# Overlapping the two halves of a chunked linear attention, with its keys by time read back from DRAM

## The chip, the cores and the metric

One core of a Trainium2 chip runs the whole program. The metric is device time in microseconds (us) of one execution; the kernel before takes 1208.92 us (median of 3 runs, 1207.57 to 1208.93).

## The reference

Three parts follow one another. The change touches the first alone, a gated linear recurrence for 4 x 8 heads, 768 steps and head size 48:

```python
scale = np.minimum(mag, 0.999) / (mag + 1e-06)          # mag = |a|
for t in range(S):
    new_re = ar * S_re - ai * S_im                      # ar, ai = scaled a at t, one per row d
    new_im = ar * S_im + ai * S_re
    S_re, S_im = new_re + outer(k[t], v[t]), new_im
    y[t] = q[t] @ S_re
```

Then a routed mixture of experts (3072 tokens, 8 experts) and a dense two-layer block; both are the same in both kernels.

## The kernel before

The function is `attention`. The 32 heads are worked in two groups of 16, in a loop `Fori(0, GROUPS)` on each engine. Within a group the sequence is cut into 8 chunks of 96 steps; 16 heads x 8 chunks fill the 128 partitions. Each group passes two stages.

The first stage goes through the 96 steps of all chunks at once, in 8 pieces of 12 steps. VectorE (DVE) forms the running product of a (`cumulate`, L400 to L411, three small instructions a step, each dependent on the one before). Between these, in numbered slots (two a step, `beside`), it places other work: |a|^2 of the next piece (`mag2`, L313), the norm of the piece before (`norm`, L342), q and k scaled by the running product (`scale_kq`, L356 to L369), and the next piece's a (`normalise`, L320 to L334). ScalarE (ACT) makes squares (L220, L243), logarithms and exponentials (`norm_recip` L249 to L251, `roots` L227 to L238), and copies the transposed q and k out of PSUM (L260). TensorE (PE) transposes the 24 blocks of a piece (L498) into four PSUM banks.

The second stage takes the group's 8 chunks in turn: scores K^T Q (L517), the transposes of K back to time order (L525, copied by ACT into `KB`, L286), the products K V for the state (L535), the outputs from masked scores and state (L549, L551), and a rotation of the state by the chunk's end decay, for which PE swaps halves (L558, state split into a high and a low part in fp32r). DVE masks scores (L441), adds the product to the state (`grown`, L453), and turns it (L461 to L470). ACT copies y and sends it to DRAM (L298, L301).

Every engine works in order and waits on semaphores; nothing reorders the work. A float32 matmul shows as two instructions in the trace, a transpose as one. The second group starts when the first has ended, since transposed q and k, the temporaries and PSUM are shared.

Of the kernel before, what the change touches and what calls it, by code (L numbers as in the profile page):

```python
# [5 lines left out]
F32 = mybir.dt.float32  # L6
F32R = mybir.dt.float32r
# [5 lines left out]
P = 128  # L13
# [27 lines left out]
def attention(nc, q, k, v, a_re, a_im, x_dram, decayed, mem, parts, psum, sem):  # L41

# [8 lines left out]
    NQ = NH // QUAD  # L51
    BG = B // GROUPS
    assert NH * NC == P and D2 <= P and CHUNK <= P
# [3 lines left out]
    xv = x_dram.rearrange("(b c t) n -> c t b n", b=B, t=CHUNK)  # L57

    A = mem("a", 2 * AB * W).rearrange("p (c a w) -> p c a w", c=2, a=AB)
    Q, K = (mem(n, 2 * W).rearrange("p (a w) -> p a w", a=2) for n in ("q", "k"))  # L60
    cum = mem("cumulative", 2 * PIECE * D2).rearrange("p (a l c d) -> p a l c d", a=2, l=PIECE, c=2)
    qs = mem("q_scaled", 2 * PIECE * D2).rearrange("p (a l c d) -> p a l c d", a=2, l=PIECE, c=2)
    ks = mem("k_scaled", 2 * PIECE * D2).rearrange("p (a l c d) -> p a l c d", a=2, l=PIECE, c=2)
    temps = mem("elementwise", 10 * W)
    squared = temps[:, 0:2 * W].rearrange("p (c w) -> p c w", c=2)
    sqr, sqi, m2, r0, r2, e, u, n2, w0, z = (temps[:, i * W:(i + 1) * W] for i in range(10))
    csq = mem("cumulative_squares", PIECE * D2)
    product = mem("step_product", 2 * D2).rearrange("p (m c d) -> p m c d", m=2, c=2)
    QT = mem("q_transposed", NH * S)[:D2].rearrange("p (h c l) -> p h c l", h=NH, c=NC)
    KT = mem("k_transposed", NH * S)[:D2].rearrange("p (h c l) -> p h c l", h=NH, c=NC)  # L70
    QTn, KTn = (t.rearrange("p h c l -> p (h c) l") for t in (QT, KT))
# [5 lines left out]

    assert 2 * NH * D <= 10 * W
    grown, turned = (temps[:D2, i * NH * D:(i + 1) * NH * D].rearrange("p (h e) -> p h e", h=NH) for i in range(2))

    high, low, swap = parts
    AT = mem("scores_masked", NH * CHUNK)[:CHUNK].rearrange("p (u h t) -> p u h t", u=NQ, h=QUAD)
    KB = mem("k_by_time", NH * D2)[:CHUNK].rearrange("p (u h d) -> p u h d", u=NQ, h=QUAD)
# [6 lines left out]
    swap_f = mem("swap", D2)[:D2]  # L90
    causal = mem("causal", CHUNK)[:CHUNK]

    psT = psum[0:4]
    psA = [psum[n][:CHUNK, 0:QUAD * CHUNK].rearrange("p (h t) -> p h t", h=QUAD) for n in (0, 1)]
    psK = [psum[n][:CHUNK, 0:QUAD * D2].rearrange("p (h d) -> p h d", h=QUAD) for n in (2, 3)]
    HB = NH // 2
# [6 lines left out]
    s_kqload = [sem("kq_loaded_even"), sem("kq_loaded_odd")]  # L103
    s_vload = [sem("values_loaded_even"), sem("values_loaded_odd")]
# [4 lines left out]
    s_scale = sem("scale_ready")  # L109
    s_cum = sem("cumulative_ready")  # L110
# [7 lines left out]
    s_ET = sem("ends_copied")  # L118
    s_qk = sem("scores_ready")
    s_mask = sem("scores_masked_ready")  # L120
    s_kt = sem("k_by_time_ready")
    s_kb = sem("k_by_time_copied")
# [4 lines left out]
    s_gh = sem("state_grown_high")  # L127
    s_gl = sem("state_grown_low")
    s_sw = sem("swapped_ready")
    s_st = sem("state_ready")  # L130
# [6 lines left out]

    DVE_STEPS = NP * (7 + 2 * PIECE - 1) + 2 * (NC - 1)  # L140

    MAG2_SLOT, NORM_SLOT, SCALE_SLOTS, NORMALISE_SLOTS = 0, 4, (6, 8, 10, 12, 14), (15, 17, 18, 20, 22)
    NORMALISE, SCALE = len(NORMALISE_SLOTS), len(SCALE_SLOTS)
    assert max(SCALE_SLOTS + NORMALISE_SLOTS) < 2 * PIECE - 1
    TR = 2 * NB * NP + 1

    with nc.Block() as block:
        @block.gpsimd
        def _(pool):
# [3 lines left out]
            nc.gpsimd.memset(swap_f, 0.0)  # L153
            nc.gpsimd.memset(causal, 1.0)
# [5 lines left out]

            nc.gpsimd.affine_select(out=swap_f, in_=swap_f, compare_op=ALU.not_equal, fill=1.0, base=-D,
                                    pattern=[[-1, D2]], channel_multiplier=1).then_inc(s_pool, 1)
            pool.wait_ge(s_pool, 2)
            nc.gpsimd.affine_select(out=swap_f, in_=swap_f, compare_op=ALU.not_equal, fill=-1.0, base=D,
                                    pattern=[[-1, D2]], channel_multiplier=1).then_inc(s_pool, 1)
            pool.wait_ge(s_pool, 3)
            nc.gpsimd.tensor_copy(swap, swap_f).then_inc(s_const, 1)

# [3 lines left out]
            with pool.Fori(0, GROUPS) as g:  # L172
                def load_values(c):

                    pool.wait_ge(s_y, g * 2 * NC + 2 * (c - 1) + START if c >= 2 else g * 2 * (NC + c - 1) + START)
                    pool.dma_start(V[:, c % 2], vv[bass.ds(g * NH, NH), c].rearrange("n t e -> t n e")).then_inc(s_vload[c % 2], 16)

                load_values(0)
                load_values(1)
                for c in range(2, NC):  # L180
                    load_values(c)

        @block.sync
        def _(sp):
            with sp.Fori(0, GROUPS) as g:
                def load_a(s):

                    sp.wait_ge(s_cum, g * NP + max(s - AB + 1, 0) + START)
                    for c, src in enumerate((arv, aiv)):
                        sp.dma_start(A[:, c, s % AB], src[bass.ds(g * P, P), s * W:(s + 1) * W]).then_inc(s_aload[s % AB], 16)  # L190

                def load_kq(s):

                    sp.wait_ge(s_kq, g * NP + max(s - 1, 0) + START)
                    for tile, src in ((K, kv), (Q, qv)):
                        sp.dma_start(tile[:, s % 2], src[bass.ds(g * P, P), s * W:(s + 1) * W]).then_inc(s_kqload[s % 2], 16)

                for s in range(AB):
                    load_a(s)
                for s in range(NP):  # L200
                    load_kq(s)
                    if s + AB < NP:
                        load_a(s + AB)

        @block.scalar
        def _(act):
            nc.scalar.preload_act_table_set("natural_log_exp_and_others")
            act.sem_inc(s_yc, START)
            act.sem_inc(s_kb, START)
            act.sem_inc(s_xs, START)  # L210

            act.wait_ge(s_const, 1)
            with act.Fori(0, GROUPS) as g:
                steps = counter(g * 6 * NP)

                def squares(s):
                    act.wait_ge(s_aload[s % AB], g * len(range(s % AB, NP, AB)) * 32 + 32 * (s // AB + 1))

                    act.wait_ge(s_m2, g * NP + s + START)
                    nc.scalar.activation(squared, A[:, :, s % AB], ACT.Square).then_inc(s_asq, 1)  # L220

                def roots(s):

                    act.wait_ge(s_m2, g * NP + s + 1 + START)

                    act.wait_ge(s_scale, g * NP + s + START)
                    nc.scalar.activation(e, m2, ACT.Ln).then_inc(s_act, 1)  # L227
                    act.wait_ge(s_act, steps(1))
                    nc.scalar.activation(r0, e, ACT.Exp, scale=-0.5).then_inc(s_act, 1)
                    nc.scalar.activation(e, e, ACT.Exp, scale=0.5).then_inc(s_act, 1)  # L230
                    act.wait_ge(s_act, steps(1))
                    nc.scalar.activation(r2, r0, ACT.Square)
                    act.wait_ge(s_act, steps(1))
                    nc.scalar.activation(e, e, ACT.Ln, bias=epsilon).then_inc(s_act, 1)
                    act.wait_ge(s_act, steps(1))
                    nc.scalar.activation(e, e, ACT.Exp, scale=-1.0).then_inc(s_act, 1)
                    act.wait_ge(s_act, steps(1))
                    nc.scalar.activation(e, e, ACT.Copy, scale=-1e-6, bias=1.0).then_inc(s_rs, 1)  # L238

                def cum_squares(s):  # L240
                    act.wait_ge(s_cum, g * NP + s + 1 + START)
                    act.wait_ge(s_norm, g * NP + s + START)
                    nc.scalar.activation(csq, cum[:, s % 2].rearrange("p l c d -> p (l c d)"),  # L243
                                         ACT.Square).then_inc(s_csq, 1)

                def norm_recip(s):
                    act.wait_ge(s_norm, g * NP + s + 1 + START)
                    act.wait_ge(s_kq, g * NP + s + START)
                    nc.scalar.activation(w0, n2, ACT.Ln).then_inc(s_act, 1)  # L249
                    act.wait_ge(s_act, steps(1))  # L250
                    nc.scalar.activation(w0, w0, ACT.Exp, scale=-1.0).then_inc(s_nrec, 1)  # L251

                def copy_transposes(s):
                    for j in range(2 * NB):
                        n = 2 * NB * s + j
                        act.wait_ge(s_tr, g * TR + n + 1 + START)
                        l0 = s * PIECE + (j % NB) * TPB
                        out = (QTn if j < NB else KTn)[:, :, l0:l0 + TPB]
                        src = psT[n % 4][:D2].rearrange("p (l n) -> p n l", l=TPB)
                        nc.scalar.copy(out, src).then_inc(s_ev, 1)  # L260

                squares(0)
                roots(0)
                squares(1)
                for s in range(NP + 2):

                    if 1 <= s <= NP:
# [1227 lines left out]
```

## Time and profile before

| | |
|---|---|
| profiled execution / its span | 1208.13 us / 1206.6 us |
| attention, first group: pieces / chunks | 16 to 158.5 / 158.5 to 260 us |
| attention, second group: pieces / chunks | 274.9 to 417.5 / 417.5 to 519.4 us |
| busy: PE, DVE, ACT | 898.2, 585.9, 405.0 us |
| mean granted TensorE clock (1 is 2.4 GHz, 0.5 is 1.2 GHz) | 0.883 |

Busy shares are means over very different stretches; the table of stretches in rows 1 is the one to read.

### The profile page before, as it was taken

What the parts mean: (1) busy time and instruction counts of PE and PEld (TensorE: products, weight loads), DVE (VectorE), ACT (ScalarE), POOL (GpSimd) and SP (SyncE); (2) the same over time, 40 slices, a digit from 0 to 9 for tenths busy, and PEclk for the clock granted to TensorE, in tenths of its full rate; (3) what the DMA queues carried; (4) which work ended last, traced back from release to release, by engine and by line L of the source; (5) the groups of instructions that cost most, each with busy time, mean ns of one, the idle gap of its engine ahead of it and who ended that gap; (6) DMA issues with size and microseconds to landing.
All of it is one profiled execution on the core that took longest, in us unless ns stands there. A gap on an engine that the chain in (4) does not pass through costs nothing. (4 is left out here: it accounts for less than half of the span.)

```text
span 1206.6 us, 16993 instructions
## 1 busy us (share of the span) xinstructions
PE 898.2 (74%) x5689; PEld 760.1 (63%) x5690; DVE 585.9 (49%) x1333; ACT 405.0 (34%) x721; POOL 75.0 (6%) x111
## 2 busy tenths in 40 slices
PE   0212499951122599965798999859999999999998
PEld 0212399951122599942576777648888888888887
DVE  6999944529999654505222221233433343333323
ACT  4565532334656522221012111213332333233322
POOL 1000000000000000000101010150101010000000
PEclk9956589985566599987799999969999999999999
DMA  3222211211221011154575643150010102000000
GB/s 104 73 79 60 71 48 41 60 42 40 79 79 40 1 41 41 50 179 197 186 284 174 203 145 130 39 150 8 27 53 27 53 9 71 1 27 1 27 1 27
DMA packets 45165, 89.47 MB, mean 74 GB/s; under 512 B 4288, under 2 KB 28096, under 8 KB 44704
## 3 DMA queue, kind: packets, MB, share of 16 engines
q1 hardware_dynamic: 35232, 67.66, 16.2%
q0 software_dynamic: 4224, 12.98, 4.3%
q10 hardware_dynamic: 5632, 7.87, 2.1%
q8 instruction: 41, 0.67, 0.2%
q14 instruction: 36, 0.29, 0.1%
HBM read 72.76 MB, written 15.73 MB: 73 GB/s over the span
## 5 line engine op out<-in xcount | busy, mean ns | idle before, releaser
L498 PE MATMUL bank<-attention 128*96 128x128 f32 x384 | 78.8, 394 | 235.9 <-ACT attention L260 147.1
L498 PEld LDWEIGHTS bank<-attention 128*96 128x96 f32 x384 | 68.8, 187 | 245.0 <-ACT attention L260 155.4
L1371 PE MATMUL bank<-dense_xT,w_in_split 128*128 128x512 f32 x864 | 214.9, 394 | 1.4 <-DVE dense_xT L1281 1.4
L1382 PE MATMUL bank<-dense_hT,w_out_split 128*128 128x512 f32 x864 | 211.6, 389 | 0.0
L1300 DVE TENSOR_TENSOR leaky<-low,bank 128x512 f32<-128x512 f32 x96 | 66.0, 688 | 248.5 <-ACT low L1335 248.5
L1371 PEld LDWEIGHTS bank<-dense_xT,w_in_split 128*128 128x128 f32 x864 | 162.4, 189 | 35.2 <-DVE dense_xT L1281 1.8
L1382 PEld LDWEIGHTS bank<-dense_hT,w_out_split 128*128 128x128 f32 x864 | 162.0, 188 | 34.4 <-DVE dense_hT L1303 0.8
L1335 ACT ACTIVATE low<-bank 128x512 f32<-128x512 f32 x96 | 57.4, 598 | 276.5 <-PE bank L1371 276.5
L549 PE MATMUL bank<-attention 96*96 96x96 f32 x512 | 85.9, 249 | 0.2
L551 PE MATMUL bank<-attention 96*96 96x96 f32 x512 | 85.2, 248 | 0.0
L1181 DVE TENSOR_SCALAR expert_hT<-bank 128x128 f32<-128x128 f32 x64 | 18.7, 292 | 119.3 <-PE bank L1123 117.6
L400 DVE TENSOR_TENSOR attention<-attention 128x192 f32<-128x192 f32 x190 | 67.9, 357 | 6.8
L1123 PEld LDWEIGHTS bank<-expert_xT,w_even 128*128 128x128 f32 x384 | 52.7, 201 | 22.4 <-issue 9.6
L1303 DVE TENSOR_TENSOR dense_hT<-leaky,dense_hT 128x512 fp32r<-128x512 f32 x96 | 65.7, 685 | 0.1
L1123 PEld LDWEIGHTS bank<-expert_xT,w_odd 128*128 128x128 f32 x384 | 51.2, 195 | 22.7 <-issue 11.4
L549 PEld LDWEIGHTS bank<-attention 96*96 96x96 f32 x512 | 64.0, 165 | 0.5 <-issue 0.5
L551 PEld LDWEIGHTS bank<-attention 96*96 96x96 f32 x512 | 64.0, 165 | 0.0
L1123 PE MATMUL bank<-expert_xT,w_even 128*128 128x128 f32 x384 | 53.6, 285 | 8.2 <-issue 7.2
L1150 ACT ACTIVATE expert_hT<-bank 128x128 f32<-128x128 f32 x64 | 17.8, 278 | 123.8 <-PE bank L1123 123.6
L1344 ACT CAST dense_hT<-leaky 128x512 fp32r<-128x512 f32 x96 | 58.8, 612 | 0.2 <-DVE leaky L1300 0.2
L1123 PE MATMUL bank<-expert_xT,w_odd 128*128 128x128 f32 x384 | 52.1, 280 | 8.3 <-issue 8.3
L517 PE MATMUL bank<-attention 96*96 96x96 f32 x512 | 54.9, 250 | 2.8 <-ACT attention L278 1.5
(174 smaller groups left out, 1235.0 us busy)
## 6 DMA issues: line engine op xcount, KB each, us to landing
w_even<-in_moe_w SPq DMA_DIRECT2D x8, 1536.0 KB, 10.3
w_odd<-in_moe_w SPq DMA_DIRECT2D x8, 1536.0 KB, 9.2
attention<-in_a_re SPq DMA_DIRECT2D x16, 288.0 KB, 2.9
attention<-in_a_im SPq DMA_DIRECT2D x16, 288.0 KB, 3.2
attention<-in_v POOLq DMA_DIRECT2D x16, 288.0 KB, 4.8
attention<-in_k SPq DMA_DIRECT2D x16, 288.0 KB, 3.7
attention<-in_q SPq DMA_DIRECT2D x16, 288.0 KB, 4.0
x_rows<-attention ACTq DMA_DIRECT2D x16, 288.0 KB, 2.6
```

Of the source, the lines that this page charges most:

```text
L400: nc.vector.tensor_tensor(product, last.unsqueeze(1).broadcast_to([P, 2, 2, D]), a[:, :, l].unsqueeze(2).broadcast_to([P, 2, 2, D]), ALU.m ...
L498: ins = nc.tensor.transpose(psT[n % 4][:D2, i * P:(i + 1) * P], tile[:, (j % NB) * TPB + i].rearrange("p c d -> p (c d)"), ident)
L517: ins = nc.tensor.matmul(psA[j % 2][:, i], KT[:, j * QUAD + i, t], QT[:, j * QUAD + i, t], start=True, stop=True)
L549: nc.tensor.matmul(psY_wide[j][:, i:i + 2], AT[:, h // QUAD, h % QUAD], V_wide[:, t % 2, h:h + 2], start=True, stop=False)
L551: ins = nc.tensor.matmul(psY_wide[j][:, i:i + 2], QT[:, h, t], state_wide[:, h:h + 2], start=False, stop=True)
L1123: ins = nc.tensor.matmul(psH[f % 4], W1[half][:, k, f * P:(f + 1) * P], xT[:, k], start=(k == 0), stop=(k == KD - 1))
L1300: nc.vector.tensor_tensor(act_h[:, g % 3], low[:, g % 3], psH[g % 3], ALU.max).then_inc(s_act, 1)
L1303: nc.vector.tensor_tensor(hT[:, (g - 1) % HR, 1], act_h[:, (g - 1) % 3], hT[:, (g - 1) % HR, 0].bitcast(F32), ALU.subtract).then_inc(s_hl, 1)
L1335: nc.scalar.mul(low[:, g % 3], psH[g % 3], 0.01).then_inc(s_low, 1)
L1344: nc.scalar.copy(hT[:, (g - 1) % HR, 0], act_h[:, (g - 1) % 3]).then_inc(s_hh, 1)
L1371: ins = nc.tensor.matmul(psH[g % 3], W_in[:, a, k, f * P:(f + 1) * P], xT[:, n % 2, b, k], start=(k == 0 and (a, b) == SPLIT[0]), stop=(k ...
L1382: ins = nc.tensor.matmul(psO[m], W_out[:, a, f, m * P:(m + 1) * P], hT[:, g % HR, b], start=(f == 0 and (a, b) == SPLIT[0]), stop=(f == KF ...
```

## The change

The two loops become one run over 16 pieces and 16 chunks, written out. While DVE works on pieces 9 to 15 (those of the second group from its second on), chunks 0 to 6 of the first group are worked in other slots of the same piece. Chunk 7 and the second group's 8 chunks follow at the end. The transposed q and k of a piece of the second group overwrite those of a chunk that is done; so they lie step by step (`p (l n)`, 128 rows n of one step side by side), and a chunk's keys are read from there with a stride of 128 words. In the first group they lie chunk by chunk, as before side by side. Transposes get two PSUM banks in place of four. Scaled k goes to DRAM (`store_k`) and comes back in time order (`load_keys`), in place of PE's transposes and ACT's copies. The swap is one float32 matmul a half, with no split state. New lines are numbered as in the changed kernel. In the diff, `load_keys` is GpSimd's, the loop with `cum_squares` ScalarE's, the slots VectorE's and the last part TensorE's.

```diff
+    MAG2_SLOT, NORM_SLOT, SCALE_SLOTS, NORMALISE_SLOTS = 0, 5, (7, 9, 10, 12, 14), (15, 17, 18, 20, 22)
+    TURN_SLOTS, EVEN_SLOT, STATE_SLOT, MASK_SLOTS, GROW_SLOTS = (1, 2), 3, 4, (6, 8, 11, 13), (16, 19)
+    def keys_of(flat, n, h):
+        g, t = divmod(n, NC)
+        if g == 0:
+            return flat.rearrange("p (c h l) -> p c h l", c=NC, h=NH)[:, t, h]
+        return flat.rearrange("p (l n) -> p n l", n=P)[:, h * NC + t]
...
+            def load_keys(n):
+                if t < 2:
+                    for done in s_kstore:
+                        pool.wait_ge(done, (g + 1) * NP // 2 * 16)
+                if m >= 2:
+                    pool.wait_ge(s_G, 2 * (m - 1))
+                pool.dma_start(KB[:, m % 2], kbv[g * NH:(g + 1) * NH, t].rearrange("n t d -> t n d")).then_inc(s_kb[m % 2], 16)
...
+            for p in range(PIECES + 1):
+                if p >= 1:
+                    cum_squares(p - 1)
+                    norm_recip(p - 1)
+                if p >= NP + 2:
+                    copy_y(p - NP - 2)
+                if p + 1 < PIECES:
+                    roots(p + 1)
+                if p >= 2 and p != NP + 1:
+                    copy_transposes(p - 2)
+                if p + 2 < PIECES:
+                    squares(p + 2)
...
+                grows, moves = p - NP - 1, p - NP - 2
+                if moves >= 0:
+                    if slot == EVEN_SLOT:
+                        decay(moves)
+                    if slot in TURN_SLOTS:
+                        turn(moves, TURN_SLOTS.index(slot))
+                    if slot == STATE_SLOT:
+                        step_state(moves)
...
+                if grows >= 0 and slot in MASK_SLOTS:
+                    mask(grows, MASK_SLOTS.index(slot))
+                if grows >= 0 and slot in GROW_SLOTS:
+                    grow(grows, GROW_SLOTS.index(slot))
...
-                        for j in range(2):
-                            pe.wait_ge(s_gl, g * 2 * (NC - 1) + 2 * t + j + 1)
-                            for part in (high, low):
...
+            for p in range(NP):
+                transposes(p)
+            transpose_ends(0)
+            for t in range(NS):
+                scores(t, 0)
+                if t:
+                    products(t)
+                    transposes(NP + t - 1)
+                scores(t, 1)
+                outputs(t)
+                if t == 0:
+                    products(t)
+                swaps(t)
...
+            for n in range(NC, CHUNKS):
+                scores(n, 0)
+                if NC < n < CHUNKS - 1:
+                    products(n)
+                scores(n, 1)
+                outputs(n)
+                if n == NC:
+                    products(n)
+                if n < CHUNKS - 1:
+                    swaps(n)
```

TensorE, in the order of its instructions, before: the head of a chunk (L517 scores, L525 transposes of K, L535 products), alone in its stage.

```order
L517 MATMUL bank<-attention 96x96 x4
L525 MATMUL bank<-attention 96x96 x4
...
L535 MATMUL bank<-attention 96x48 x8
...
L549 MATMUL bank<-attention 96x96
L551 MATMUL bank<-attention 96x96
...
L558 MATMUL bank<-state_high,swap_rounded 96x384
L558 MATMUL bank<-state_low,swap_rounded 96x384
```

TensorE in the changed kernel, chunk 1 of the first group beside piece 10 (L625 swap of chunk 0, L586 scores, L599 products, L564 transposes of piece 8, L614 and L617 outputs).

```order
L625 MATMUL bank<-attention 96x384 x2
L586 MATMUL bank<-attention 96x96 x8
L599 MATMUL bank<-attention 96x48 x16
L564 MATMUL bank<-attention 96x128 x24
L586 MATMUL bank<-attention 96x96 x8
L614 MATMUL bank<-attention 96x96
L617 MATMUL bank<-attention 96x96
```

The transposes of a piece now stand between the first and the second half of a chunk's scores.

ScalarE before, in a piece of the first stage: norm (L249, L251), roots (L227 to L238), and the copies of transposes (L260).

```order
L249 ACTIVATE attention<-attention 128x576 [waits kq_scaled,norm_ready]
L251 ACTIVATE attention<-attention 128x576 [waits attention_act_step]
L227 ACTIVATE attention<-attention 128x576 [waits scale_ready,mag2_ready]
...
L238 ACTIVATE attention<-attention 128x576 [waits attention_act_step]
L260 COPY attention<-bank 96x128x4 [waits transposed]
```

ScalarE in the changed kernel, piece 10 (L285, L287 norm, L320, L324 copy and store of y, L260 to L271 roots, L306 copies of transposes).

```order
L285 ACTIVATE attention<-attention 128x576 [waits kq_scaled,norm_ready]
L287 ACTIVATE attention<-attention 128x576 [waits attention_act_step]
L320 COPY attention<-bank 96x384 [waits y_ready] x2
L324 DMA x_rows<-attention 96x2x384 [waits y_copied]
L260 ACTIVATE attention<-attention 128x576 [waits a_scaled,scale_ready,mag2_ready]
...
L271 ACTIVATE attention<-attention 128x576 [waits attention_act_step]
L306 COPY attention<-bank 96x512 [waits y_ready,transposed]
L306 COPY attention<-bank 96x512 [waits transposed] x5
```

The copy and store of y now stand ahead of the roots, and the copies of transposes still stand behind both.

VectorE in the changed kernel, the middle of piece 10: L383 is the norm (slot 5), the two L422 are the masks of slots 6 and 11 (those of slots 8 and 13 left out), L406 and L409 belong to the scaling of k, L497 to L504 to the running product.

```order
L383 SCALAR_TENSOR_TENSOR attention<-attention 128x576 [waits cumulative_squared]
...
L422 TENSOR_TENSOR attention<-bank,attention 96x384 [waits y_ready,scores_ready]
...
L406 SCALAR_TENSOR_TENSOR attention<-attention 128x576 [waits attention_dve_step]
L502 TENSOR_TENSOR attention<-attention 128x48 [waits attention_dve_step]
L504 TENSOR_TENSOR attention<-attention 128x48
L422 TENSOR_TENSOR attention<-bank,attention 96x384 [waits scores_ready]
L497 TENSOR_TENSOR attention<-attention 128x192 [waits attention_dve_step]
L409 SCALAR_TENSOR_TENSOR attention<-attention 128x576 [waits attention_dve_step]
```

In the kernel before, no mask stood between the instructions of a piece.

## Rows read from the trace of the kernel before

**Rows 1.** Stretches: length, busy PE, PEld, DVE, ACT, POOL (count), clock, DMA share, GB/s

```profile
145.40:158.50 13.10, 7.43 (x35) 6.40 (x35) 6.47 (x8) 8.91 (x16) 0.00 (x0) 0.55 0.55 180
158.50:260.00 101.50, 100.08 (x1132) 98.60 (x1132) 49.34 (x88) 28.09 (x58) 6.87 (x8) 1.00 0.17 43
260.00:274.90 14.90, 0.00 (x0) 0.00 (x0) 4.90 (x7) 6.76 (x9) 0.96 (x1) 0.60 0.17 42
274.90:404.20 129.30, 31.50 (x160) 27.98 (x160) 124.88 (x372) 73.50 (x113) 0.00 (x0) 0.57 0.16 55
404.20:417.50 13.30, 7.75 (x35) 6.47 (x35) 6.47 (x8) 8.93 (x16) 0.00 (x0) 0.54 0.00 0
417.50:519.40 101.90, 100.22 (x1134) 98.70 (x1134) 49.70 (x91) 28.10 (x58) 5.88 (x6) 1.00 0.15 39
```

**Rows 2.** Timeline, DVE within one piece: start, duration, engine, line, operation

```profile
321.41 0.36 DVE L400 TENSOR_TENSOR attention<-attention 128x192 f32<-128x192 f32 x1
321.69 0.75 DVE L313 SCALAR_TENSOR_TENSOR attention<-attention 128x576 f32<-128x576 f32 x1
...
322.48 0.20 DVE L407 TENSOR_TENSOR attention<-attention 128x48 f32<-128x48 f32 x1
322.71 0.36 DVE L400 TENSOR_TENSOR attention<-attention 128x192 f32<-128x192 f32 x1
323.11 0.21 DVE L405 TENSOR_TENSOR attention<-attention 128x48 f32<-128x48 f32 x1
...
323.75 0.75 DVE L342 SCALAR_TENSOR_TENSOR attention<-attention 128x576 f32<-128x576 f32 x1
```

**Rows 3.** Timeline, ACT in the same piece

```profile
324.53 0.68 ACT L249 ACTIVATE attention<-attention 128x576 f32<-128x576 f32 x1 [2.04 <-DVE attention L342]
...
325.83 0.67 ACT L227 ACTIVATE attention<-attention 128x576 f32<-128x576 f32 x1
...
330.37 3.18 ACT L260 COPY attention<-bank 96x512 f32<-96x512 f32 x6
```

**Rows 4.** Timeline, the last piece's transposes of the first group

```profile
152.31 5.16 PE L498 MATMUL bank<-attention 128*96 128x128 f32 x24 [1.44 <-DVE attention L369]
...
153.44 0.58 ACT L260 COPY attention<-bank 96x512 f32<-96x512 f32 x1 [1.94 <-PE bank L498]
154.29 0.58 ACT L260 COPY attention<-bank 96x512 f32<-96x512 f32 x1 [0.27 <-PE bank L498]
```

**Rows 5.** Groups by form: busy, mean ns of one, idle before

```profile
L441 DVE TENSOR_TENSOR attention<-bank,attention 96x384 f32<-96x384 f32 x61 | 32.2, 545 | 15.6 <-PE bank L517 15.6
L298 ACT COPY attention<-bank 96x384 f32<-96x384 f32 x30 | 14.3, 476 | 64.0 <-PE bank L551 64.0
L461 DVE TENSOR_TENSOR attention<-attention 96x768 f32<-96x768 f32 x14 | 13.4, 954 | 63.0 <-PE bank L558 63.0
```

**Rows 6.** Timeline, PE through the second chunk of the first group

```profile
171.46 0.84 PE L517 MATMUL bank<-attention 96*96 96x96 f32 x8
...
175.62 2.84 PE L535 MATMUL bank<-attention 96*96 96x48 f32 x32
...
178.30 0.37 PE L549 MATMUL bank<-attention 96*96 96x96 f32 x2
...
183.72 0.40 PE L558 MATMUL bank<-state_high,swap_rounded 96*96 96x384 f32 x1
...
184.48 0.84 PE L517 MATMUL bank<-attention 96*96 96x96 f32 x8
```

**Rows 7.** Groups, DVE in routing: the same reduction over strided and over near words

```profile
L968 DVE TENSOR_REDUCE slot<-before 128x24 f32<-128x192 f32 x1 | 0.6, 616 | 0.0
L910 DVE TENSOR_REDUCE best<-logits 128x24 f32<-128x192 f32 x1 | 0.4, 353 | 0.0
```

**Rows 8.** DMA issues: queue, count, KB each, median us to landing

```profile
attention<-in_v POOLq DMA_DIRECT2D x16, 288.0 KB, 4.8
x_rows<-attention ACTq DMA_DIRECT2D x16, 288.0 KB, 2.6
```

More of the change, by code:

```diff
@@ L205, in _ @@
+            load_a(0)
+            load_kq(0)
+            load_a(1)
+            load_kq(1)
+            load_a(2)
+            for p in range(2, PIECES):
+                if p + 1 < PIECES:
+                    load_a(p + 1)
+                store_k(p - 2)
+                load_kq(p)
+            store_k(PIECES - 2)
+            store_k(PIECES - 1)
         @block.scalar
@@ new lines, in mask, with grow @@
+            def mask(n, j):
+                if n == 0 and j == 0:
+                    dve.wait_ge(s_const, 3)
+                dve.wait_ge(s_qk, n * NQ + j + 1)
+                if n and not j:
+                    dve.wait_ge(s_y, 2 * n)
+                nc.vector.tensor_tensor(AT[:, j], psA[j % 2], causal.unsqueeze(1).broadcast_to([CHUNK, QUAD, CHUNK]),
+                                        ALU.mult).then_inc(s_mask, 1)
+            def grow(n, j):
+                m = step_of(n)
+                h = slice(j * HB, (j + 1) * HB)
+                if n % NC:
+                    dve.wait_ge(s_st, m)
+                dve.wait_ge(s_G, 2 * m + j + 1)
+                if n % NC:
+                    nc.vector.tensor_tensor(grown[:, h], state[:, h], psG[j], ALU.add).then_inc(s_gr, 1)
+                else:
+                    nc.vector.tensor_copy(grown[:, h], psG[j]).then_inc(s_gr, 1)
@@ new lines, in _ @@
+            mag2(0)
+            for n in range(NORMALISE):
+                normalise(0, n)
+            for p in range(PIECES):
+                cumulate(p)
+            norm(PIECES - 1)
+            for j in range(2):
+                turn(NS - 1, j)
+            decay(NS - 1)
+            scale_kq(PIECES - 1, 0)
+            step_state(NS - 1)
+            for n in range(1, SCALE):
+                scale_kq(PIECES - 1, n)
+            for j in range(NQ):
+                mask(NS, j)
+            for j in range(NQ):
+                mask(NC, j)
@@ L474, in _ @@
+            for n in range(NC, CHUNKS - 1):
+                for j in range(2):
+                    grow(n, j)
+                for j in range(2):
+                    turn(n, j)
+                mask(n + 1, 0)
+                decay(n)
+                mask(n + 1, 1)
+                step_state(n)
+                for j in range(2, NQ):
+                    mask(n + 1, j)
+            done = steps(0)
+            dve.wait_ge(s_dve, done)
             nc.vector.tensor_reduce(under, least, AX_X, ALU.min).then_inc(s_dve, 1)
-            dve.wait_ge(s_dve, GROUPS * DVE_STEPS + 1)
+            dve.wait_ge(s_dve, done + 1)
@@ new lines, in transposes @@
+            def transposes(p):
+                pe.wait_ge(s_kq, p + 1)
+                for j in range(2 * NB):
+                    n = turn_of(p, j)
+                    if n >= 2:
+                        pe.wait_ge(s_ev, n - 1)
+                    tile = (qs if j < NB else ks)[:, p % 2]
+                    for i in range(TPB):
+                        ins = nc.tensor.transpose(psT[n % 2][:D2, i * P:(i + 1) * P],
+                                                  tile[:, j % NB * TPB + i].rearrange("p c d -> p (c d)"), ident)
+                    ins.then_inc(s_tr, 1)
@@ new lines, in products @@
+            def products(n):
+                m = step_of(n)
+                pe.wait_ge(s_kb[m % 2], 16 * (m // 2 + 1))
+                pe.wait_ge(s_vload[n % 2], 16 * (n // 2 + 1))
+                for j in range(2):
+                    if m:
+                        pe.wait_ge(s_tu, 2 * (m - 1) + j + 1)
+                    for i in range(HB):
+                        h = j * HB + i
+                        ins = nc.tensor.matmul(psG[j][:, i], KB[:, m % 2, h], V[:, n % 2, h], start=True, stop=True)
+                    ins.then_inc(s_G, 1)
@@ new lines, in swaps @@
+            def swaps(n):
+                m = step_of(n)
+                for j in range(2):
+                    pe.wait_ge(s_gr, 2 * m + j + 1)
+                    nc.tensor.matmul(psG[j].rearrange("p h e -> p (h e)"), swap,
+                                     grown[:, j * HB:(j + 1) * HB].rearrange("p h e -> p (h e)"),
+                                     start=True, stop=True).then_inc(s_sw, 1)
+            for p in range(NP):
+                transposes(p)
+            transpose_ends(0)
```

658 lines of the change are left out of this document (310 added, 348 removed).

## Prediction

> **What bounds the kernel now.** I read the table of stretches first. It splits attention into stretches that each have another limit [rows 1]. In the pieces (274.9 to 404.2) DVE is busy 124.9 of 129.3 us and PE 31.5, at a granted clock of 0.57, near the lower level of 1.2 GHz. In the chunks (158.5 to 260, 417.5 to 519.4) PE is busy 100 of 101.5 us at clock 1.00 (2.4 GHz), and DVE half the time. Between them lie two stretches with nobody at work in full: 13.1 us of last scaling and transposes, 14.9 us in which the second group starts anew. So DVE's and PE's stages alternate, and work of one that is put under the other is worth up to a whole chunk stage. Then I read the timelines inside one piece and one chunk for what each instruction occupies.
>
> From the end of the first group's running product (145.4) to the end of attention (519.4) the kernel needs 13.1 + 101.5 + 14.9 + 129.3 + 13.3 + 101.9 = 374.0 us. Everything the change moves lies in it; before it the order of the pieces is the same but for a slot, and what comes after attention is not touched.
>
> **The sum, piece by piece.** All from 145.4 on.
>
> *Piece length.* An instruction of 0.36 us that is followed by an independent one occupies 0.28 (321.41 to 321.69); without one, the dependent next instruction starts after 0.40 (322.71 to 323.11). An odd slot left empty costs 0.23 after L407 against 0.12 filled [rows 2]. So an instruction in a slot occupies its duration less 0.08, and filling an empty slot gives back 0.12. The first piece lacks norm and scaling (six instructions, 4.5 net), the last the preparing of a following a (six, 3.7 net), hence a full piece is (129.3 + 4.5 + 3.7) / 8 = 17.2 us.
>
> *The joint.* The stretches 145.4 to 158.5, the chunks and the restart go from here: 129.5 us. Piece 7 gets the 3.7 of preparing piece 8, and piece 8 takes 17.2.
>
> *Piece 9* holds the first chunk's four masks and two copies of the state: 6 x 0.465 less five filled slots is +2.2, 19.4. ACT must first finish the transposes of pieces 6 and 7 in one go, on two banks. From 9.5 us into piece 8 that is six copies, squares, six copies and the ends, some 11.5 us, over at 21, so that the norm is about 2.4 us late: 21.8.
>
> *Pieces 10 to 14.* Four masks (545 ns), two `grow` and two turns (of the masks' size, from PSUM too), decay and state (954 each) [rows 5], each less 0.08, are 5.5 us; ten more filled slots give back 1.2: 21.5. Then a new wait. The mask of slot 11 needs scores that PE issues only behind that piece's 24 transposes; these need two banks emptied by ACT; and ACT copies only behind norm, y copies and roots. In time from the norm's start in slot 5: 0.78 to ACT's first logarithm, 1.30 to the roots, 4.54 to the first copy [rows 2, 3]; the y copies add about 1.4 (two of 0.48 [rows 5] and an issue of some 0.4). The first copy is at 8.0. On two banks, at the lower clock, four transposes take 0.86 (5.16 / 6) and a copy 0.58 [rows 4]: the sixteen that wait for a bank end 0.6 + 4 x 0.86 = 4.1 after the first copy begins, four heads' scores need 0.7 to 1.4 and 0.25 to be seen. The mask can start at 13.4, and by the slots it is due at 5.8: DVE stands 7.6 us. Behind the mask on DVE stand the running product and the rest of k's scaling, so the whole piece slides: 29.1, five times, 145.5. PE's own work in such a piece at 1.2 GHz is 128 instructions of 0.174, swaps and transposes, 30 us, at 2.4 GHz 15. I expect it mixed, so that PE follows just behind DVE.
>
> *Piece 15* has no roots and no next a: 17.8 + 2.4 of the same wait = 20.2.
>
> *To the first score of the second group.* Norm, turns, state and scaling to 10.2; chunk 7's masks, scores and outputs to 17.6; its y copies, then piece 15's transposes on two banks: 23.5, against 13.3 before. Store and load of the keys run beside this. A store of 288 KB lands in 2.6 and a strided load of 288 KB in 4.8 [rows 8], so 576 KB each at most 5.2 and 9.6. The load is queued on GpSimd behind the values, which wait for chunk 7's outputs, and lands by about 28. The products come at 29: hidden, and if it takes 3 us more, 2 us of stall, once.
>
> *Second group's chunks.* A chunk is 13.0 us of PE (171.46 to 184.48): 4.16 scores and transposes of K, 2.7 products, 5.4 outputs, 0.76 swaps [rows 6]. Sixteen transposes go (-1.3 with their changes). A float32 swap has no row: at least the 0.76 of now, at most four instructions of 0.35 (four times the 0.087 that 96 columns take), 1.4; I take 1.3, nearest that rate. That is 12.15 six times. The first chunk needs no state (10.0), the last takes 10.7 as now: 93.6. DVE's chain stays under PE, since turns, decay and state end 4 us after the swap and PE has 5.5 us of scores and products by then.
>
> 3.7 + 17.2 + 21.8 + 145.5 + 20.2 + 23.5 + 93.6 = 325.5 us, 48.5 less than 374.0.
>
> **The unknown price.** In the second group's chunks the keys and queries are words 512 bytes apart: 8 chunks x 16 heads x 2 instructions of scores and 7 x 32 of outputs on the state, 480 instructions, all on PE's critical path. No PE row reads so. From below nothing: near words are the fastest pattern shown, so no gain is likely. From above: DVE's reduction takes 616 ns with words 96 bytes apart and 353 side by side [rows 7], 1.37 ns more for each of 192; on 96 columns 0.13 us an instruction, 63 us in all. The DVE row is the nearest, since it reads the same memory; but PE takes 0.9 ns a column in float32 already, and may hide part. I take half, 0.066 us: 31.6, less 1 in the last chunk, which waits anyway. So the gain is 48.5 - 30.6 = 18 us, and from the profiled execution's 1208.1 (its span 1206.6 and 1.5 around it, 0.8 under the median) the forecast is 1190 us.
>
> The Trainium skill, "SBUF — State Buffer", section "Door 1: The DMA port swizzle (why `[64,N]` ≈ `[32,N]`)", says that SBUF is read in lines of 16 bytes and that an access that goes to a new line each time pays a penalty. It gives no price for PE; the DVE pair of rows agrees with it, and no row shows it on PE. By it the cost would not be nothing, and the rival with the full price stands beside it.
>
> **Rivals.**
> 1. *Strided reads cost PE nothing.* For it: PE takes float32 columns at 0.9 ns, slower than DVE its words. Against: the DVE pair. 1208.1 - 48.5 = 1160. Chance 0.31.
> 2. *Strided reads cost PE all that they cost DVE.* +63 us on the second group's chunks: 1223, slower than before. It decides from 0.10 us an instruction up (48.5 / 480), then the overlap is paid back in full. The full chunk would go from 12.15 to about 20 us. Chance 0.20.
> 3. *PE becomes the bound of pieces 10 to 15*, at the lower clock throughout: 30 us of work plus gaps, some 32 a piece, and in my forecast 15 us more: 1205. For it: clock 0.57 in the pieces [rows 1]; against: it rises where PE works on. Chance 0.04.
> 4. *The wait at slot 11 does not come* (the copies are ready, or PE gets round them): five times 7.6 and 2.4 less, 1150. Against it stands the order of ACT and PE, written out. Chance 0.03.
>
> **How the numbers follow.** The forecast case, 1190, has 0.42 and runs from 1175 to 1205 by the share of the stride's price. The range takes in rival 1, most of rival 2 and part of the rest: 1150 to 1223. About 0.2% (2.4 us) is what a measurement can tell. Faster: 0.93 of the forecast, rivals 1 and 4 and some of 3, 0.75. Slower: rival 2 and a little of the forecast and 3, 0.21. The same: 0.04.
>
> **What would show it.** Attention's end in the changed trace says most: 501 for the forecast, 471 for rival 1, 534 for rival 2. A period of pieces 10 to 14 near 29 us, with DVE's mask waiting about 7.6 for PE each time and PE for ACT's copies, shows the wait; 21.5 shows rival 4. The restart stretch must be gone. In the second group's chunks the spacing of the score instructions is 0.087 for rival 1, 0.15 for mine, over 0.2 for rival 2, beside outputs on the values that stay at 0.087. I am wrong altogether if GpSimd's key loads hold PE in every chunk, or if the pieces before the ninth get longer than 17.2.

## The result and the profile after

The changed kernel takes 1218.82 us (median of 4 runs, 1215.56 to 1223.48) against 1208.24 for the kernel before on the same chip: the ratio is 1.0091, 95% interval 1.0071 to 1.0112. It is slower by 10.6 us; 1190 was forecast. The profiled execution took 1219.69, its span 1218.0.

I read the table of stretches first, as in [rows 1] (same columns): a full piece without a chunk (piece 8), pieces 10 to 13 with chunks beside them, the way from the end of piece 14 to the first score of the second group, and that group's chunks.

```profile
147.04:164.10 17.06, 6.16 (x32) 4.57 (x32) 16.65 (x51) 12.84 (x21) 1.95 (x2) 0.60 0.36 110
184.04:298.97 114.93, 81.54 (x630) 72.82 (x628) 85.23 (x234) 48.51 (x76) 8.24 (x8) 0.73 0.39 107
328.11:374.41 46.30, 36.61 (x286) 32.72 (x286) 28.52 (x71) 17.38 (x30) 3.89 (x4) 0.78 0.20 61
374.41:530.21 155.80, 155.80 (x991) 150.85 (x990) 44.47 (x76) 7.49 (x16) 10.75 (x11) 0.73 0.22 51
```

The first three come out nearly as forecast: the first score of the second group is issued at 374.4, where the sum has 377.3. The loss is all in the last line. The second group's chunks were to take 93.6 us without a price for strided reads and 124.2 with the one that I chose; they take 155.8. PE is busy in every microsecond of it, and yet the mean granted clock is 0.73, where PE's busy chunks stood at 1.00 in [rows 1].

The overlapped pieces first. DVE's timeline at the mask of slot 11, in piece 10, and PE's at the same time (start, duration, engine, line, operation, idle time before it and its releaser); they answer to [rows 2 to 4].

```profile
194.75 0.19 DVE L504 TENSOR_TENSOR attention<-attention 128x48 f32<-128x48 f32 x1
202.63 0.55 DVE L422 TENSOR_TENSOR attention<-bank,attention 96x384 f32<-96x384 f32 x1 [7.70 <-PE bank L586]
```

```profile
191.28 1.91 PE L564 MATMUL bank<-attention 128*96 128x128 f32 x8
197.78 3.70 PE L564 MATMUL bank<-attention 128*96 128x128 f32 x16 [4.60 <-ACT attention L306]
201.28 2.00 PE L586 MATMUL bank<-attention 96*96 96x96 f32 x16
203.11 0.33 PE L614 MATMUL bank<-attention 96*96 96x96 f32 x2
```

Eight transposes fill the two banks, the other sixteen wait for ACT's copies, the scores stand behind them, and DVE waits 7.70 us for these (6.8 to 7.8 in the pieces after it; 7.6 was forecast). The instruction that closes a piece's running product starts at 184.04, 213.12, 241.30, 270.45, 298.97 and 328.11, so that pieces 10 to 14 take 28.8 us on average (29.1).

Then PE within one chunk of the second group, which answers to [rows 6].

```profile
434.95 3.21 PE L586 MATMUL bank<-attention 96*96 96x96 f32 x16
437.98 2.86 PE L599 MATMUL bank<-attention 96*96 96x48 f32 x32
440.68 3.34 PE L586 MATMUL bank<-attention 96*96 96x96 f32 x16
443.84 0.51 PE L614 MATMUL bank<-attention 96*96 96x96 f32 x2
444.13 0.53 PE L617 MATMUL bank<-attention 96*96 96x96 f32 x2
444.45 0.53 PE L614 MATMUL bank<-attention 96*96 96x96 f32 x2
...
448.75 0.33 PE L614 MATMUL bank<-attention 96*96 96x96 f32 x2
448.92 0.49 PE L617 MATMUL bank<-attention 96*96 96x96 f32 x2
449.24 0.33 PE L614 MATMUL bank<-attention 96*96 96x96 f32 x2
...
452.71 1.46 PE L625 MATMUL bank<-attention 96*96 96x384 f32 x4
454.00 0.54 PE L586 MATMUL bank<-attention 96*96 96x96 f32 x2
```

Sixteen score instructions occupy 3.03 us, 0.19 each, where 0.087 is the pace of near words [rows 6]. In the outputs one has to look at starts. From 448.75 on, a pair on the values (L614, near words) occupies 0.17 and a pair on the state (L617, strided queries) 0.32. Before 448 both occupy 0.31 to 0.32, the pair with near words too. The stretches of this chunk show why.

```profile
431.00:441.00 10.00, 10.00 (x77) 9.44 (x77) 3.94 (x6) 0.47 (x1) 0.98 (x1) 1.00 0.23 59
442.00:448.00 6.00, 6.00 (x38) 6.00 (x38) 2.03 (x4) 0.00 (x0) 0.12 (x1) 0.50 0.43 98
449.00:453.00 4.00, 4.00 (x32) 3.88 (x32) 0.00 (x0) 0.57 (x2) 0.00 (x0) 1.00 0.00 0
```

The granted clock falls from 2.4 to 1.2 GHz in the middle of a stretch in which PE never stops, and comes back some 7 us later. The chunk takes 19.05 us where the sum has 12.15 before the price of the stride, and 16.4 with 0.066 us for each of its 64 strided instructions.

The keys' way through DRAM costs nothing that can be seen. Queue, count, KB each and median us to landing (beside [rows 8]):

```profile
k_rows<-attention SPq DMA_DIRECT2D x16, 576.0 KB, 3.2
attention<-k_rows POOLq DMA_DIRECT2D x14, 576.0 KB, 6.0
```

They land sooner than the bounds of 5.2 and 9.6, and no product waits for one.

### The profile page after: what moved, and what is told of

Same layout as the page of the kernel before. It is cut to its first block and busy times, and to the rows that moved or that the text cites. A ratio compares the mean times of both kernels' runs of the same rounds, so it can differ in the third digit from the quotient of the medians.

```text
span 1218.0 us, 14897 instructions
## 1 busy us (share of the span) xinstructions
PE 967.0 (79%) x5401; PEld 810.6 (67%) x5402; DVE 562.4 (46%) x1303; ACT 366.3 (30%) x637; POOL 88.6 (7%) x124
## 5 line engine op out<-in xcount | busy, mean ns | idle before, releaser
L564 PE MATMUL bank<-attention 128*96 128x128 f32 x384 | 80.0, 387 | 156.6 <-ACT attention L306 118.0
L564 PEld LDWEIGHTS bank<-attention 128*96 128x96 f32 x384 | 60.7, 179 | 173.4 <-ACT attention L306 130.0
L614 PE MATMUL bank<-attention 96*96 96x96 f32 x512 | 96.7, 289 | 0.3 <-DVE attention L422 0.3
L617 PE MATMUL bank<-attention 96*96 96x96 f32 x448 | 95.0, 300 | 0.0
L586 PEld LDWEIGHTS bank<-attention 96*96 96x96 f32 x512 | 81.0, 246 | 10.4 <-issue 5.7
L586 PE MATMUL bank<-attention 96*96 96x96 f32 x512 | 83.0, 332 | 4.6 <-DVE attention L422 4.6
L422 DVE TENSOR_TENSOR attention<-bank,attention 96x384 f32<-96x384 f32 x64 | 35.1, 550 | 96.0 <-PE bank L586 95.2
L614 PEld LDWEIGHTS bank<-attention 96*96 96x96 f32 x512 | 77.7, 205 | 0.5 <-DVE attention L422 0.5
L617 PEld LDWEIGHTS bank<-attention 96*96 96x96 f32 x448 | 76.6, 217 | 0.0
L599 PE MATMUL bank<-attention 96*96 96x48 f32 x448 | 59.2, 310 | 14.2 <-DVE attention L451 14.2
L599 PEld LDWEIGHTS bank<-attention 96*96 96x96 f32 x448 | 58.5, 229 | 15.1 <-issue 15.1
L1217 PEld LDWEIGHTS bank<-expert_xT,w_even 128*128 128x128 f32 x384 | 53.0, 202 | 22.7 <-issue 10.0
L497 DVE TENSOR_TENSOR attention<-attention 128x192 f32<-128x192 f32 x190 | 66.8, 352 | 2.7
L1217 PEld LDWEIGHTS bank<-expert_xT,w_odd 128*128 128x128 f32 x384 | 50.1, 192 | 22.4 <-issue 10.8
```

The costliest lines, as they stand in the source:

```text
L497: nc.vector.tensor_tensor(product, last.unsqueeze(1).broadcast_to([P, 2, 2, D]), a[:, :, l].unsqueeze(2).broadcast_to([P, 2, 2, D]), ALU.m ...
L564: ins = nc.tensor.transpose(psT[n % 2][:D2, i * P:(i + 1) * P], tile[:, j % NB * TPB + i].rearrange("p c d -> p (c d)"), ident)
L586: ins = nc.tensor.matmul(psA[j % 2][:, i], keys_of(turned_k, n, h), keys_of(turned_q, n, h), start=True, stop=True)
L599: ins = nc.tensor.matmul(psG[j][:, i], KB[:, m % 2, h], V[:, n % 2, h], start=True, stop=True)
L614: ins = nc.tensor.matmul(psY_wide[j][:, i:i + 2], AT[:, h // QUAD, h % QUAD], V_wide[:, n % 2, h:h + 2], start=True, stop=t == 0)
L617: ins = nc.tensor.matmul(psY_wide[j][:, i:i + 2], keys_of(turned_q, n, h), state_wide[:, h:h + 2], start=False, stop=True)
```

## The experiments

**Near words for the second group's operands.** The address alone changes; the words are those of other steps, so the scores and outputs of the second group are others.

```diff
-        return flat.rearrange("p (l n) -> p n l", n=P)[:, h * NC + t]
+        return flat.rearrange("p (c h l) -> p c h l", c=NC, h=NH)[:, t, h]
```

> The changed kernel, but the second group's scores and outputs read their keys and queries side by side in place of 128 words apart (they are the words of other steps, so the second half of the tokens gets other values). Theory S (the stride is the whole loss of the last stage, in the reads themselves and in the lower granted clock that follows from them): the chunks of the second group take 94 us in place of 156 (12.2 each), the granted clock there is 1.00, attention ends near 468, the kernel near 1157 us. Theory C (the clock falls there for another reason, such as the new order of work or the float32 swaps): scores fall to 0.087 us an instruction but the clock stays near 0.74, chunks of 15 us or more, kernel 1180 or above. Theory D (traffic of the keys through DRAM slows PE's reads): scores stay at 0.19 us, kernel 1215.

Measured: 1157.51 us, ratio to before 0.9572 (0.9548 to 0.9595). PE in one chunk, and the stage as a stretch:

```profile
412.77 1.52 PE L586 MATMUL bank<-attention 96*96 96x96 f32 x16
414.12 2.84 PE L599 MATMUL bank<-attention 96*96 96x48 f32 x32
416.81 1.56 PE L586 MATMUL bank<-attention 96*96 96x96 f32 x16
418.20 0.33 PE L614 MATMUL bank<-attention 96*96 96x96 f32 x2
...
423.64 1.46 PE L625 MATMUL bank<-attention 96*96 96x384 f32 x4
424.94 0.50 PE L586 MATMUL bank<-attention 96*96 96x96 f32 x4
```

```profile
374.00:470.00 96.00, 94.33 (x1005) 87.87 (x1004) 43.69 (x76) 10.94 (x23) 13.67 (x14) 1.00 0.40 91
```

Theory S holds. The clock stays at 1.00 and a chunk takes 12.17 us. Set side by side, from one start to the next:

| part of a chunk | changed | near words |
|---|---|---|
| scores, first half | 3.03 | 1.35 |
| products | 2.70 | 2.69 |
| scores, second half | 3.16 | 1.39 |
| outputs | 8.87 | 5.44 |
| swaps | 1.29 | 1.30 |
| chunk | 19.05 | 12.17 |

A strided score costs 0.108 us more ((6.19 - 2.74) / 32), a strided output 0.08 at clock 1.00 (0.32 less 0.17, over two). The stage is 63.4 us longer (155.8 against 92.4, 378.44 to 470.87). Both traces hold the same instructions there, so the time from each start to the next can be summed by kind. The 256 scores take 26.0 us more and the 224 outputs on the state 16.9, together 42.9. Products, swaps and outputs on the values read as before, and take 20.4 us more: this is the part of the lower clock, which in other chunks than this one falls on the products, too (5.25 us in place of 2.7 for 32).

The strided instructions themselves hardly answer to the clock. At either level a score takes 0.19 us and an output on the state 0.16; an instruction with near words takes 0.085 at clock 1.00 and 0.16 at 0.50. So the stride costs an output nothing more while the clock is low.

**The kernel before with its transposed q and k laid step by step**, nothing else changed.

```diff
-    QT = mem("q_transposed", NH * S)[:D2].rearrange("p (h c l) -> p h c l", h=NH, c=NC)
...
+    QT, KT = (t.rearrange("p (l h c) -> p h c l", h=NH, c=NC) for t in (turned_q, turned_k))
```

> The kernel before, with nothing changed but where transposed q and k lie: step by step, so that every chunk's PE reads of them are 128 words apart. Theory S: 0.105 us more for each of 32 score and 16 transpose instructions of a chunk and 0.08 for 32 output ones, 7.6 us a chunk; 16 chunks are 120 us, so 1330 us, and 1350 or more if the granted clock falls below 1.00 in the chunks as it does after the change. Theory C: 1330 with the clock at 1.00 all through the chunks. Theory D: below 1215.

Measured: 1362.42 us, one run. The first group's chunks as a stretch, beside the second line of [rows 1]:

```profile
158.50:330.00 171.50, 171.50 (x1087) 171.20 (x1088) 51.85 (x88) 27.28 (x56) 6.84 (x7) 0.71 0.10 25
```

So the price, and the fall of the clock, come with the layout alone and need neither the overlap nor keys from DRAM nor the float32 swap: theory S holds, with its lower clock. Here two stages pay it, a chunk taking some 23 us where 13.0 stood [rows 6].

**One operand near, the other strided.** First the queries near (the moving operand of the scores, the stationary one of the outputs), the keys strided; then the counterpart.

```diff
-  ... keys_of(turned_k, n, h), keys_of(turned_q, n, h),
+  ... keys_of(turned_k, n, h), near_of(turned_q, n, h),
...
-  ... keys_of(turned_q, n, h), state_wide[:, h:h + 2],
+  ... near_of(turned_q, n, h), state_wide[:, h:h + 2],
```

> The changed kernel, but the second group's queries are read side by side (other steps' words); its keys, the stationary operand of the scores, stay 128 words apart. If the stationary load alone sets the pace, scores stay at 0.19 us an instruction and the outputs' pairs go back to 0.17 for two: 18 us less for the outputs and part of the clock's share, 1190 to 1200 us. If the moving operand sets it, scores fall to 0.087 as well and the kernel to 1165.

> The change, but the keys, the stationary operand of the scores, are read from near words (of another step: the values of the output are others), and the queries, the moving operand of the scores and the stationary one of the outputs on the values, stay strided. The counterpart with the queries near took 0.17 us a score and 1197 us in all. If each strided operand alone sets the pace, a score takes 0.16 to 0.19 us here too and the strided queries still slow half of the outputs: 1205 to 1217. If only the stationary operand costs, the scores take 0.085 us at clock 1.00 and the time is 1175 to 1190.

Measured: 1197.43 and 1210.54, one run each. PE's scores and the products after them, queries near, then keys near (once at the lower clock, once at clock 1.00):

```profile
412.15 2.72 PE L589 MATMUL bank<-attention 96*96 96x96 f32 x16
414.71 2.84 PE L602 MATMUL bank<-attention 96*96 96x48 f32 x32
```

```profile
392.11 2.83 PE L589 MATMUL bank<-attention 96*96 96x96 f32 x16
394.76 5.22 PE L602 MATMUL bank<-attention 96*96 96x48 f32 x32
...
413.10 2.80 PE L589 MATMUL bank<-attention 96*96 96x96 f32 x16
415.72 2.86 PE L602 MATMUL bank<-attention 96*96 96x48 f32 x32
```

Either strided operand alone slows a score to 0.16 us at clock 1.00 (2.56 and 2.62 over 16), and both together to 0.19: they hide in each other for the most part. With the queries near neither expectation came true as it stood (0.16 is between its 0.19 and 0.087, the time is in the first one's range); with the keys near the first did. In the second pair of rows the products run at the lower clock (5.22 for 32), and the scores beside them take as long as at clock 1.00 (2.65 against 2.62). At the lower clock near words would take 0.16 too, so the stride is what such a score waits for at clock 1.00 alone.

**Smaller steps.** The words of an operand lie 2, 4 or 16 words apart in place of 128; which words they are changes, the counts do not. The edit for 4 words (the others have 2 and 16 in its place):

```diff
-        return flat.rearrange("p (l n) -> p n l", n=P)[:, h * NC + t]
+        i = h * NC + t
+        return flat.rearrange("p (g l k) -> p g k l", l=CHUNK, k=4)[:, i // 4, i % 4]
```

> The change, with the second group's keys and queries read 2 words (8 bytes) apart in place of 128 words; the words are other ones, so the values of the output differ. With near words a score took 0.085 us and the time was 1157.5; with 128 words apart 0.19 us and 1219. Theory L (the price is one new 16-byte line a word, so two words in a line pay half of it): scores of 0.13 to 0.15 us, 1180 to 1195. Rival F (any step over one word pays in full): 0.19 us and 1215 to 1222. Rival G (the price grows with the step): 0.085 to 0.10 us here and at most 1165.

> The same with words 4 apart (16 bytes). Theory L: every word lies in a line of its own, so the whole price is paid: 0.19 us a score, 1215 to 1222. Rival F: the same. Rival G: little over the near words, at most 1175.

> The same with words 16 apart (64 bytes). Theory L and rival F: 0.19 us a score, 1215 to 1222, as with 4 and with 128 words. Rival G: between the run with 4 words apart and the change, 1175 to 1210.

Measured: 1156.35, 1237.37 and 1213.77, one run each. Sixteen scores and what follows them, at clock 1.00, and a stretch, for steps of 2, 4 and 16:

```profile
421.07 1.58 PE L587 MATMUL bank<-attention 96*96 96x96 f32 x16
422.49 2.84 PE L600 MATMUL bank<-attention 96*96 96x48 f32 x32
...
380.00:470.00 90.00, 87.53 (x924) 82.25 (x922) 41.62 (x73) 6.98 (x15) 10.77 (x11) 1.00 0.33 79
```

```profile
388.92 2.96 PE L587 MATMUL bank<-attention 96*96 96x96 f32 x16
391.71 2.86 PE L600 MATMUL bank<-attention 96*96 96x48 f32 x32
...
380.00:470.00 90.00, 90.00 (x538) 84.89 (x537) 25.25 (x43) 3.79 (x8) 8.80 (x9) 0.56 0.25 58
```

```profile
413.12 2.77 PE L587 MATMUL bank<-attention 96*96 96x96 f32 x16
415.71 2.86 PE L600 MATMUL bank<-attention 96*96 96x48 f32 x32
...
380.00:470.00 90.00, 90.00 (x601) 86.28 (x600) 25.94 (x45) 4.75 (x10) 9.79 (x10) 0.71 0.27 62
```

None of the three theories is right as it stood. Words 8 bytes apart cost next to nothing (0.089 us a score against 0.085, clock 1.00), against L and F. Words 16 bytes apart take 0.17 at once, and 64 bytes apart no more (0.16), against G. L has the place of the threshold, not its half price below it. The Trainium skill, "SBUF — State Buffer", section "Door 1: The DMA port swizzle (why `[64,N]` ≈ `[32,N]`)", says that SBUF has lines of 16 bytes, that at least two accesses to a line are needed for the full rate, and that an access that goes to a new line pays a penalty. The trace agrees with where the price begins: two words a line 0.089 us, one word a line 0.17. Why 16 bytes apart keeps the clock lower than 512 bytes do (0.56 against 0.73), so that this run is the slowest of them, stays open.

**Another order on PE**: in each chunk beside a piece, the transposes of the piece go behind the second scores and the outputs.

```diff
                 if t:
                     products(t)
-                    transposes(NP + t - 1)
                 scores(t, 1)
                 outputs(t)
                 if t == 0:
                     products(t)
+                else:
+                    transposes(NP + t - 1)
```

> The changed kernel, but beside pieces 10 to 15 TensorE takes both halves of a chunk's scores and its outputs first and the transposes of the piece after them. Theory W (the mask of slot 11 stands for scores that wait behind transposes that wait for ScalarE): the wait of about 7.3 us a piece goes, pieces 10 to 14 take 21.5 to 22.5 us in place of 28.8, the kernel 1182 to 1187 us. Rival L (PE's work at the lower clock is the bound of these pieces, 30 us): the wait only moves to another instruction, pieces stay at 27 us or more, the kernel above 1208.

Measured: 1191.42 us, ratio to before 0.9863 (0.9839 to 0.9887). DVE's four masks in piece 10:

```profile
192.63 0.55 DVE L422 TENSOR_TENSOR attention<-bank,attention 96x384 f32<-96x384 f32 x1
194.87 0.55 DVE L422 TENSOR_TENSOR attention<-bank,attention 96x384 f32<-96x384 f32 x1
197.41 0.55 DVE L422 TENSOR_TENSOR attention<-bank,attention 96x384 f32<-96x384 f32 x1
199.05 0.55 DVE L422 TENSOR_TENSOR attention<-bank,attention 96x384 f32<-96x384 f32 x1
```

No wait at slot 11; pieces end at 186.59, 207.89 and 230.68, 21.3 and 22.8 apart, and pieces 10 to 14 take 22.4 on average, as theory W has it and near the 21.5 that the prediction had for a piece without the wait. Piece 9 takes 22.7 in place of 19.9, which is some of what is missing to the expected 1182 to 1187; but it takes 22.7 with near words and the old order as well, so this is not the order's doing. So the order of two blocks of code on PE cost 27.4 us, and rival 4's place was real.

**ScalarE copies each chunk's keys and queries into near words**, two chunks ahead, in memory that the scaling of the pieces no longer needs; then **the same with the other order on PE**. These two compute the reference in full.

```diff
...
-        return flat.rearrange("p (l n) -> p n l", n=P)[:, h * NC + t]
+        return (k_near if flat is turned_k else q_near)[n % 2][:, h]
...
+            def copy_near(n):
...
+                for near, flat in ((k_near, turned_k), (q_near, turned_q)):
+                    src = flat.rearrange("p (l h c) -> p c h l", h=NH, c=NC)[:, n % NC]
+                    nc.scalar.copy(near[n % 2], src).then_inc(s_near, 1)
...
+                if n >= NC and half == 0:
+                    pe.wait_ge(s_near, 2 * (n - NC) + 2)
...
```

> The change as it is, but ScalarE copies the keys and the queries of each chunk of the second group, two chunks ahead, out of the strided layout into four buffers of near words, and TensorE reads those. Theory S (TensorE's strided reads are the whole loss of the second group, their lower clock with them): the chunks of the second group come 12.2 us apart as in the run with near words, the clock is 1.00 there, and the time is that run's 1157.5 us and 2 to 6 us for the first two copies, which stand between the joint's last turn and the first score: 1160 to 1164. Rival A (ScalarE pays for the strided reads in TensorE's place): two copies of 768 words a partition take over 5.5 us a chunk, with the 6.5 us that ScalarE already works in a chunk more than the 12.15 us that a chunk has, and the chunks come over 13 us apart: above 1170.

> The staged copies by ScalarE and, with them, the order on TensorE of the earlier run (each chunk's products ahead of its second half of scores, the turns of a piece behind the outputs). If the two losses, the wait at slot 11 and the strided reads, are separate, their gains add: 1218.8 less 27.4 (that order) less 56 (staged copies) = 1135, 1130 to 1140. If they are not separate (the second order leaves TensorE idle ahead of the second group, or brings the lower clock back there), less is left: 1140 to 1160.

Measured: 1163.34 us (ratio 0.963, 0.9614 to 0.9646) and 1135.76 us (ratio 0.9399, 0.9383 to 0.9414). From the first of the two, ACT's copies ahead of the first score and in a later chunk, PE's first scores, and two stretches:

```profile
373.72 10.98 ACT L363 COPY attention<-attention 96x1536 f32<-96x1536 f32 x4
...
388.09 5.67 ACT L363 COPY attention<-attention 96x1536 f32<-96x1536 f32 x2 [0.40 <-ACT attention L325]
...
379.24 5.23 PE L610 MATMUL bank<-attention 96*96 96x96 f32 x32 [5.82 <-ACT attention L363]
...
400.00:425.00 25.00, 25.00 (x274) 23.72 (x273) 11.79 (x20) 13.43 (x9) 3.91 (x4) 1.00 0.42 100
425.00:450.00 25.00, 25.00 (x275) 23.72 (x274) 11.79 (x20) 13.31 (x8) 2.93 (x3) 1.00 0.29 72
```

ACT pays the strided reads in PE's place: 5.7 us of copies a chunk, 1.85 ns a word, against 1.14 for its near copies out of PSUM (583 ns for 512) and 1.18 for near words of SBUF (0.68 us for 576 [rows 3]). But ACT has the time, 13.4 us busy of 25, and PE runs at clock 1.00. My expectation had two slips: a copy has 1536 words a partition and not 768, and the 6.5 us of ACT in a chunk contain the copies. What is paid is the wait for the first two copies, 5.82 us that PE stands ahead of the first score, and after it the first chunk's 32 scores at the lower clock (5.23 us), which make that chunk 12.00 us long in place of 9.99 with near words. The kernel takes 5.8 us more than with near words. Here every chunk reads its own words, so the run with near words was not fast for the other words that it read. The second kernel shows that the two losses are separate: attention's last copy of y starts at 446.19 in place of 473.68, 27.5 sooner, as much as the order alone gave (27.4). It is the fastest of all, 6.0% under the kernel before.

## Why the prediction was wrong

The overlap was worth what the sum said. What the strided reads cost turned the sign: their price was set too low, and a lower clock that came with them was not in the sum.

- *Pieces and joint* (right in the sum): piece 8 17.1 (17.2), piece 9 19.9 (21.8), pieces 10 to 14 144.1 (145.5), piece 15 21.0 (20.2), to the first score 25.3 (23.5); piece 7's end came 1.6 later (3.7). Sum 229.0 from 145.4 on, forecast 231.9. Piece 9 was wrong in its mechanism: the 2.4 us for a late norm did not come. In the experiments it takes 22.4 to 22.8, with another wait of 2.74 us, of DVE for the first chunk's products: these run at the lower clock there (5.25 us for 32 in the run with near words, 2.84 in the changed kernel's trace).
- *The wait at slot 11* (right): 7.7 us, by the mechanism named, and removed by another order. Rival 3's 32 us a piece did not come.
- *Second group's chunks without a price for the stride* (right): 92.4 with near words, 93.6 forecast, 12.17 a chunk against 12.15. The terms written out for a chunk (13.0 less 1.3, and a swap of 1.3 for 0.76) give 12.24 and not 12.15, a slip of some 0.5 us in all. Rival 1's 1160 is 1157.5 in that run.
- *The unknown price* (wrong, the step that failed): "I take half, 0.066 us" an instruction, 30.6 us, with the clock left at 1.00. The runs show 42.9 us for the 480 strided instructions, 0.10 a score and 0.08 an output, and 20.4 on top for the lower clock, which the step put at nothing. Together 63.4. By itself the price would still have left a gain: it is 0.09 an instruction on average, below the 0.10 that pays back the overlap, and 42.9 of the 48.5 us. It took the lower clock to turn the sign. Counted up: 48.5 less 63.4, and 2.9 and 1.2 us by which pieces and chunks came out shorter than forecast, is a loss of 10.8 us; the kernel is 10.6 slower.
- *The row behind the price*, DVE's two reductions [rows 7] (one a sum, the other a maximum): its 0.13 us on 96 columns is too much for both kinds, its half too little for both. The reason for the halving, that PE's 0.9 ns a float32 column may hide part of the read, is true in part: while the clock is low an output's strided read is hidden whole (0.16 us with it and without), and at clock 1.00 0.08 of it shows. But 0.9 ns is not a pace of the moving columns: [rows 6] has products of 48 such columns in the same 0.084 us (2.68 over 32).
- *Rival 2* came true in its time (1223 against 1218.8; attention's end 534 against 530.7) by luck: its 63 us are a price of 0.13 us that no instruction paid, and the lower clock made up the difference. "Beside outputs on the values that stay at 0.087" was wrong: they took 0.16 at the lower clock.

What I could have weighed is how sharp the tipping point was: from 0.10 us an instruction the overlap was paid back, and the only row for a strided read stood above it. Why the clock falls while PE reads words that lie apart stays open.

## What to carry to other kernels

Price a new layout by the engine that reads it on the critical path, and look at the clock there: here float32 operands with words 16 bytes or more apart took PE about twice the time at clock 1.00, the granted clock fell and slowed the work beside them, and the two ate all that a well-planned overlap gave. Where an engine with time to spare can copy the operands side by side ahead of their use, little is paid: here 5.8 us in place of 61. And where an in-order engine gets two streams of work, put first what another engine waits for, and behind it what must itself wait: the order of two blocks was worth 27 us here.

## What the runs showed of the hardware

- In the second group's chunks PE's granted clock fell to 0.50 while PE was busy without a gap, in every run that read its operands 16 bytes or more apart (stage means of 0.55 to 0.76). It did so in none that read them nearer (0.96 to 1.00; the low clock there stands beside a wait of PE, 5.82 us ahead of the first score with staged copies). With words 16 bytes apart it stood at 0.56 on the mean. What it answers to was not settled.
- A strided score took 0.16 to 0.19 us at either clock; an instruction with near words took 0.085 at 1.00 and 0.16 at 0.50.
- Words 8 bytes apart cost PE next to nothing (1156.4 us against 1157.5, a chunk 12.40 against 12.17).
